# Clearing order, waits and load issue in the opening of a fused linear-attention and MoE kernel

## The diff under test

ScalarE waits for the number of clears that covers the tiles it writes next, instead of for eight clears at once. GpSimd clears in the order rt[0], rk0[0], rt[1], rk0[1], wide, rk1, rk2. Of round 0's loads, those of head h = 1 for w of both pairs and r and k of pair 0 (eight issues) go to ScalarE, ahead of its first copy; the others stay with SyncE, which loads r and k of pair 1 alone. The number of loads and their bytes are the same.

```diff
+        def load_nat(eng, rd, s, x, h):
+            dst = nat[s][:, x].rearrange("p (g i n) -> p g i n", i=2, n=TOK)
+            src = (r_v, k_v, w_v)[x][rd * 4 + 2 * s + h]
+            for i in range(2):
+                eng.dma_start(dst[:, :, i, HB * h:HB * h + D], src[:, :, i]).then_inc(nat_loaded[s][x], 16)
...
-            for s, x in ((0, 2), (1, 2), (0, 0), (0, 1), (1, 0), (1, 1)):
+            for s, x in ((0, 2), (1, 2), (0, 0), (0, 1)):
+                load_nat(sp, 0, s, x, 0)
+            for x in range(2):
                 for h in range(2):
-                    load_nat(0, s, x, h)
+                    load_nat(sp, 0, 1, x, h)
...
-            for n, tile in enumerate(rt + rk0 + rk1 + rk2 + wide):
+            for n, tile in enumerate([rt[0], rk0[0], rt[1], rk0[1]] + wide + rk1 + rk2):
                 if n:
                     pool.wait_ge(rows_zero, n)
-                pool.memset(tile[96:P] if n < 8 else tile[:], 0.0).then_inc(rows_zero, 1)
+                pool.memset(tile[:] if n in (4, 5) else tile[96:P], 0.0).then_inc(rows_zero, 1)
...
+            for s, x in ((0, 2), (1, 2), (0, 0), (0, 1)):
+                load_nat(act, 0, s, x, 1)
             act.wait_ge(u_turned, 1)
...
-            act.wait_ge(rows_zero, 8)
-            inputs_out(0, 0, 12)
-            act.wait_ge(rows_zero, 10)
+            inputs_out(0, 0, 4)
+            act.wait_ge(rows_zero, 2)
+            inputs_out(0, 4, 4)
+            act.wait_ge(rows_zero, 4)
+            inputs_out(0, 8, 4)
+            act.wait_ge(rows_zero, 6)
             for s in range(2):
                 widen(0, s, 1)
+            act.wait_ge(rows_zero, 10)
```

More of the change, by code:

```diff
@@ L305, in next_nat @@
                         sp.wait_ge(t_full, t_use[rd - 1, s, x, 1] + 1)
-                    load_nat(rd, s, x, h)
+                    load_nat(sp, rd, s, x, h)
             def whole_nat(rd, s):
```

## What the kernel has to compute

```
# 1. attention with decay: B=4, H=8, S=768, D=48; for each head, for t in range(S):
y[t]  = r[t] @ (state + (u * k[t]) outer v[t])
state = w[t][:, None] * state + k[t] outer v[t]
# 2. soft MoE on x = y, 3072 x 384: 8 experts of 4 slots, hidden 1024
logits = x @ phi
slots  = softmax(logits, over tokens).T @ x
x      = softmax(logits, over slots) @ (relu(slots @ w1[e]) @ w2[e])
# 3. feed-forward: hidden 2048
out = relu(x @ w_in)**2 @ w_out
```

## Where the time went without the edit

| | |
|---|---|
| time, median of three runs | 556.15 us |
| the profiled execution's own time | 555.19 us |
| its span | 553.4 us |
| TensorE busy | 485.5 us (88%) |
| VectorE busy | 334.6 us (60%) |
| ScalarE busy | 332.8 us (60%) |
| GpSimd busy | 13.7 us (2%) |
| SyncE's queue on the chain that ended last | 4% of the span |
| mean granted TensorE clock | 0.953 of full speed |

### One profiled run, no edit

How to read it: one execution, slowest core, us unless ns; L and a number is a source line. 1 busy time by engine, 2 the same in 40 slices (tenths; PEclk the granted TensorE clock), 3 DMA queues, 4 the chain that set the end, 5 groups by cost and what they waited for, 6 DMA issues and landing times.

```text
span 553.4 us, 18757 instructions
## 1 busy us (share of the span) xinstructions
PE 485.5 (88%) x7850; PEld 425.1 (77%) x7850; DVE 334.6 (60%) x583; ACT 332.8 (60%) x689; POOL 13.7 (2%) x21
## 2 busy tenths in 40 slices
PE   1778889798989898678698879999999999999996
PEld 0557768677777777667333469999999999999996
DVE  5688868587878788925341167555555555555552
ACT  1787677686868687434221276656565656565653
POOL 9000000000000000000000000000000000000000
PEclk9998989798989899959889979999999999999999
DMA  6885565736262621293799730101010101010101
GB/s 112 146 213 103 150 113 152 137 70 117 57 118 52 114 56 34 59 403 136 238 390 369 260 114 1 44 1 44 1 43 2 43 0 43 0 43 1 44 1 43
DMA packets 119788, 56.23 MB, mean 102 GB/s; under 512 B 102944, under 2 KB 116256, under 8 KB 119328
## 3 DMA queue, kind: packets, MB, share of 16 engines
q1 hardware_dynamic: 116512, 42.54, 31.1%
q10 hardware_dynamic: 3200, 12.58, 6.1%
HBM read 50.38 MB, written 4.72 MB: 100 GB/s over the span
## 4 chain that ended last, share of the span: by engine, by line
PE 72%; ACT 11%; issue 7%; SPq 4%; DVE 4%; DMA 0%; ACTq 0%; DVEq 0%
PE bank L707 12%; PE bank L708 12%; PE bank L709 12%; ACT wide L802 4%; PE ybank L485 4%; PE lbank L468 4%; PE ybank L501 4%; PE lbank L451 4%; PE bank L697 4%; SPq L289 4%; PE tbank L402 3%; PE tbank L415 2%; PE bank L646 2%; PE bank L623 2%; ACT wl L743 2%
## 5 line engine op out<-in xcount | busy, mean ns | idle before, releaser
L707 PE MATMUL bank<-wo_high,h_high 128*128 128x384 f32 x384 | 129.6, 337 | 1.8 <-DVE h_low L1207 1.6
L708 PE MATMUL bank<-wo_low,h_high 128*128 128x384 f32 x384 | 129.0, 336 | 0.0
L709 PE MATMUL bank<-wo_high,h_low 128*128 128x384 f32 x384 | 128.9, 336 | 0.0
L953 ACT ACTIVATE h_relu<-bank 128x384 f32<-128x384 f32 x128 | 62.9, 492 | 74.4 <-PE bank L697 74.1
L1205 DVE CAST h_high<-h_sq 128x384 fp32r<-128x384 f32 x128 | 46.0, 359 | 96.7 <-PE bank L709 88.0
L1041 DVE TENSOR_TENSOR rk<-rk,wl 112x768 f32<-112x768 f32 x80 | 76.3, 954 | 36.7 <-PE lbank L468 19.9
L707 PEld LDWEIGHTS bank<-wo_high,h_high 128*128 128x128 f32 x384 | 72.6, 189 | 3.2 <-issue 2.7
L1207 DVE TENSOR_TENSOR h_low<-h_sq,h_high 128x384 fp32r<-128x384 f32 x128 | 71.5, 558 | 4.5
L708 PEld LDWEIGHTS bank<-wo_low,h_high 128*128 128x128 f32 x384 | 72.7, 189 | 0.0
L709 PEld LDWEIGHTS bank<-wo_high,h_low 128*128 128x128 f32 x384 | 72.5, 189 | 0.0
L957 ACT ACTIVATE h_sq<-h_relu 128x384 f32<-128x384 f32 x128 | 67.4, 527 | 4.1
(11 more groups left out here) (123 smaller groups left out, 532.5 us busy)
## 6 DMA issues: line engine op xcount, KB each, us to landing
w_sb<-in_moe_w_dram ACTq DMA_DIRECT2D x8, 1536.0 KB, 8.7
w_hi<-in_moe_w_dram SPq DMA_DIRECT2D x16, 384.0 KB, 8.0
nat<-in_w_dram SPq DMA_DIRECT2D x64, 72.0 KB, 2.4
nat<-in_r_dram SPq DMA_DIRECT2D x64, 72.0 KB, 2.5
nat<-in_k_dram SPq DMA_DIRECT2D x64, 72.0 KB, 2.4
v_tok<-in_v_dram SPq DMA_DIRECT2D x32, 144.0 KB, 3.1
w_lo<-in_moe_w_dram SPq DMA_DIRECT2D x1, 4608.0 KB, 16.8
out_dram<-o_sb SPq DMA_DIRECT2D x8, 576.0 KB, 3.0
```

The lines of the kernel that those rows point to most:

```text
L707: nc.tensor.matmul(acc, hi, wo_high[:, fb, :], start=(fb == 0), stop=False)
L708: nc.tensor.matmul(acc, hi, wo_low[:, fb, :], start=False, stop=False)
L709: last = nc.tensor.matmul(acc, lo, wo_high[:, fb, :], start=False, stop=(fb == NF - 1))
L953: nc.scalar.activation(h_relu[fb % 2][:], h_bank[fb % 2][:, 0:GT * P], ACT.Relu).then_inc(relu_done, 1)
```

## A guess before measuring

It took the kernel to be bound, where the change acts, first by ScalarE's wait for clears, then by the loads. 4.2 us for SyncE's issues plus 0.3 us for levels gave 556.15 - 4.5 = 551.7 us, 8 in 10 between 548.8 and 555.0.

## Measured

New time over old: 0.9905, so faster.

The changed kernel takes 550.43 us (median of ten runs, 546.43 to 558.49) beside 555.17 us before (ten runs, 552.13 to 557.36). The ratio is 0.9905, with a 95% interval of 0.9881 to 0.9929: 0.95% faster, which is 5.3 us, with 3.9 to 6.6 us as the bounds.

What follows compares the result with a forecast made beforehand.

Steps and rivals of the forecast that it cites:

- the gain is set by the landing of this tile: Opening, round 1's w: the chain runs over SyncE's queue and its landing at 28.45 us; 4.2 us for everything behind.
- eight issues fewer on SyncE: SyncE's queue in the opening: it loses eight load issues, 8 x 0.53 = 4.2 us.
- ScalarE's first copy: Opening: first copy of w comes at about 7.0 us, 6.3 us sooner, once the wait for clears is gone.
- the issues were placed behind the load of the activation table: ScalarE's opening: eight issues of 0.51 us each follow the table load (end 2.03) and end near 6.2 us.
- held by its own constants: VectorE in the opening: its constants, instead of ScalarE, hold it until 9.93 us, still some 6 us sooner.
- at most 4.3 us could be won on the loads: DMA engines, 1.55 to 28.45 us: already 0.84 busy with one issuer, so at most about 0.16 x 27 = 4.3 us.
- 0.3 us for levels that then run with less waiting: Levels after the opening's loads: less waiting gives 0.3 us more, on top of 4.2 us.
- The 4.5 us of the sum: Whole kernel: later rounds and both feed-forward stages move up, 556.15 - 4.5 = 551.7 us.
- The prediction's way to the other side: Gain stays in the opening through delayed round 2 loads or a lower clock; ends at 556.5 us; no separate chance given.

## Review

### Why the prediction was right, and where its steps missed

The main cause of the measured gain: before the change two paths of nearly equal length ended at the same transposes, those of round 1's w for the second pair of heads, at 28.58 us. TensorE itself was ready at 28.32 us, after ScalarE's 10.08 us wait for GpSimd's clears, and the tile landed at 28.45 us, behind SyncE's row of issues. The change lets ScalarE wait only for the clears that it needs and gives eight of SyncE's load issues to ScalarE, which shortens both paths: the transposes start at 24.66 us, 3.92 us sooner, and the kernel is 0.95% faster (5.3 us, 3.9 to 6.6). With the new waits and the new order of the clears alone the kernel took 556.39 us (ratio 1.0028, 0.9990 to 1.0067), and with the split of the loads alone 556.91 us (1.0004, 0.9963 to 1.0045), beside 555.97 us for the kernel before in the same set of runs: each half by itself gives nothing that could be measured, together they give it all. TensorE's pace in the opening differs between executions (last section), so which path ends last by 0.13 us in one trace need not be the same in all; that the two are nearly equal is what the runs with one half each bear out.

- The prediction said that the gain is set by the landing of this tile, and sized it as eight issues fewer on SyncE, 8 x 0.53 = 4.2 us. That held within 0.3 us: the issue of the tile moved from 24.48 to 20.51 us (3.97 us), the landing from 28.45 to 24.53 (3.92 us). With the new waits, one issuer, and SyncE's five issues for v and phi moved behind this tile, the tile was turned at 25.42 us and the kernel took 552.22 us, 0.58% less than before (0.18% to 0.99%), which ties the time to the landing a second time. The Trainium skill, "DMA: Bandwidth & Descriptors", section "Issuing engines are not separate DMA queues", says that initiating DMAs on several engines "will only save the time on the sequencer it takes to initiate the DMA". In this case the trace agrees: what was saved is issue time. The page calls that time usually small relative to the transfer; here it was 0.53 us for each of the eight beside a median of 2.4 us to landing, and their sum, 4.2 us, is close to the lead of 3.92 us.
- It said that ScalarE's first copy would come at about 7.0 us instead of 13.29. It came at 6.72. The way there was wrong in one step: the issues were placed behind the load of the activation table, ending near 6.2 us. In fact the eight issues start at 0.76 and end near 4.98 us, and the table load follows from 5.01 to 6.29 us. The order made little difference to the sum: the first copy came 0.3 us before the forecast.
- It said that VectorE would then be held by its own constants until 9.93 us, some 6 us sooner than before. The constants ended later, at 10.74 us, since the clear of `ybank` now waits 0.84 us for the copies of u, which stand behind ScalarE's issues. The pairwise products start at 10.78 instead of 16.07 us, 5.3 us sooner. It did not set the gain: TensorE, with this work behind it, was ready at 23.50 us and idled 1.16 us for the landing.
- It said that at most 4.3 us could be won on the loads, because the DMA engines were already 0.84 busy with one issuer. This step failed. With two issuers their share went to 1.21 and 1.26 between 4 and 8 us, and the rate from 130 to 137 GB/s to 237 to 238: a share of 0.84 in this view left far more room than 16%, and a share above 1 shows that it isn't a fraction of what the engines can do. With one issuer the rate was held by the issues: 72 KB every 0.53 us is about 136 GB/s. The bound of 4.3 us came out near the 4.2 us of the issues by luck.
- The prediction added 0.3 us for levels that then run with less waiting, and took 4.5 us in all from 556.15 us. No row shows the 0.3 us. The 4.5 us of the sum are inside the measured 3.9 to 6.6 us, and the rest of the 5.3 us, 1.4 us over the lead at the turn, is not told apart from the runs' own scatter. The forecast of 551.7 us lies 1.3 us over the measured 550.43, and 1.0 us of that is the starting time, 556.15 us in three runs and 555.17 in ten. In the two profiled executions the lead was 1.5 us at 177 us, 4.7 us at 250 us and 4.4 us at the end, with a granted clock of 0.87 beside 0.95 between 28 and 100 us and 0.95 beside 0.93 between 100 and 240 us.
- The prediction's way to the other side was a gain that stays in the opening, because round 2's loads or a lower clock take it back. It did not happen: the gain reaches the end. In the profiled pair the lead did fall to 1.5 us at 177 us and came back; that the clock did this is suggested by the granted clocks just given, not shown.

### What to carry to other kernels

Where a long wait ends just before another path does, look for the second path before pricing the removal of the first: take the tile at which they meet, and write down for each path when it would be ready alone. A change that seems useless by itself may be half of one that works, so the two have to be tried together as well as apart. Loads can be held by the engine that issues them, as here with one issue of 72 KB every 0.53 us (130 to 137 GB/s with one issuer, 237 to 238 with two). Then the order of the issues matters as well as their number: with the new waits, moving five issues behind the tile gave 3.2 us without a second issuer (first what is waited for first).

### What the runs showed of the hardware

TensorE's pace in the opening differs between executions, and the granted clock doesn't show it there. Rows of the kernel before, and then of the changed kernel:

```profile
13.85 3.02 PE L402 MATMUL tbank<-ident,nat 128*112 128x128 f32 x12 [6.95 <-ACT wl L743]
...
17.32 0.95 PE L402 MATMUL tbank<-ident,nat 128*112 128x128 f32 x6 [0.45 <-ACT rk L743]
```

```profile
7.29 3.03 PE L404 MATMUL tbank<-ident,nat 128*112 128x128 f32 x12 [1.00 <-ACT wl L745]
...
18.96 1.27 PE L453 MATMUL lbank<-wide,rk 128*64 128x64 f32 x24 [0.25 <-DVE aa L1071]
...
20.17 0.54 PE L404 MATMUL tbank<-ident,nat 128*112 128x128 f32 x3
```

Three transposes of `nat` take 0.54 us later on and some 0.75 us in the first microseconds (in the changed kernel twelve in 3.03 us from 7.29 on), with a granted clock of 1.00 in the windows of both. The faster pace is first seen at 17.32 us in the trace before, at 20.17 us in that of the changed kernel, and at 10.83 us when v and phi were also issued later, although TensorE's instructions up to there were the same and started within 0.11 us of the changed kernel's. The first six transposes, at the slow pace, take 1.50 us, as long as six took with the new waits alone at 28.69 us, where the granted clock was 0.50, the 1.2 GHz level. The Trainium skill, "TensorE: Matmul & The Clock Gate", section "What's actually happening", says that the throttled state is the default and that activity releases it; the slow first durations agree with that, the granted clock of 1.00 beside them does not.

An idle that is followed by a lower clock has a price of its own. With the new waits alone TensorE stood idle for 3.01 us ahead of its turn at 28.69 us, and the granted clock was 0.50 from 28 to 32 us and 0.65 from 32 to 36 us, where in the kernel before the change it was 1.00 in both. From the turn to the first products of level 4 it took 36.44 - 28.69 = 7.75 us, in the kernel before 34.98 - 28.58 = 6.40 us:

```profile
34.98 0.90 PE L468 MATMUL lbank<-rk 64*64 64x32 f32 x48
```

```profile
36.44 0.90 PE L468 MATMUL lbank<-rk 64*64 64x32 f32 x48
```

So 1.35 us were lost in this stretch, behind a wait that had itself brought no loss. How much of it is left at the end is not shown, since the kernel before met its own lower clock later, 0.64 from 40 to 44 us. That the idle made the clock fall is read from their order in the trace; no run of its own has shown it.
